# The last 512 tokens of a three-way maximum product: plain products replaced by Strassen's on halves of 256 tokens

### What does this kernel compute?

```python
def sm_attn(qq, kk, vv): ...            # softmax(scale * qq @ kk.T) @ vv
x = sm_attn(q, packed, packed)          # packed = sm_attn(p, k, v); 8 x 576 = 4608 tokens, 512 features
h = x @ w_in                            # 512 -> 1024
solu = h * softmax(h)
x = layernorm(solu) * g_ln @ w_out      # 1024 -> 512
# third stage, where the change acts (float32 in and out):
h = np.maximum(np.maximum(x @ w1, x @ w2), x @ w3)   # [4608, 512] @ [512, 768]
out = h @ w_out2                                     # [4608, 768] @ [768, 512]
```

### What does the change do?

The last 512 tokens become a fifth span with halves of 256 tokens in place of 512: `plain_group` and what belongs to it on the other engines are gone, and the seven products run there with 256 columns. Slot loads of that span carry seven operands instead of four. The operand A21, which no product uses alone, is no longer split or stored. Output tiles of the last span stay four.

```diff
-FOUR = TOKENS // (2 * BLK)
-TPF = 2 * TPB
+HALVES = (512, 512, 512, 512, 256)
+SPANS = len(HALVES)
+SPAN_TILES = tuple(2 * n // P for n in HALVES)
+FIRST_TILE = tuple(itertools.accumulate((0, *SPAN_TILES[:-1])))
...
             def load_slot(g):
-                t, s = divmod(g, GROUPS)
                 if g >= RING:
                     sp.wait_ge(g_filled, group_end(g - RING))
-                if t < FOUR:
-                    dst, src = slots[g % RING][:, :, :, :, :], w_dram[s][:, 1:8]
-                else:
-                    dst, src = slots[g % RING][:, 0:4, :, :, :], w_dram[s][:, 0:4]
...
+                sp.dma_start(slots[g % RING][:, :, :, :, :].rearrange("p o e k n -> p (o e k n)").bitcast(F32),
+                             w_dram[g % GROUPS][:, 1:8].rearrange("p o e k n -> p (o e k n)")).then_inc(slot_loaded[g % RING], 16)
...
-                pool.tensor_scalar(stage[:, 0:4, 0, :, :], raw, 1.0, None, ALU.mult).then_inc(weight_hi, 1)
+                plain = raw[:, 1:4]
+                pool.tensor_scalar(stage[:, 1:4, 0, :, :], plain, 1.0, None, ALU.mult).then_inc(weight_hi, 1)
...
-                pool.dma_start(w_dram[s][:, 0:4], stage[:, 0:4, :, :, :].bitcast(F32)).then_inc(w_stored[0], 16)
+                pool.dma_start(w_dram[s][:, 1:4], stage[:, 1:4, :, :, :].bitcast(F32)).then_inc(w_stored[0], 16)
...
             def group(g):
                 t, s = divmod(g, GROUPS)
-                w = slots[g % RING]
+                w, cols = slots[g % RING], slice(0, HALVES[t])
...
                         for e, (i, j) in enumerate(PASSES):
-                            last = pe.matmul(ps[:, group_bank(g, k), :], w[:, a - 1, i, kk, :], ys[:, b, j, kk, :],
+                            last = pe.matmul(ps[:, group_bank(g, k), cols], w[:, a - 1, i, kk, :], ys[:, b, j, kk, cols],
...
-            def plain_group(g):
-                s = g - GROUPS * FOUR
-                w = slots[g % RING]
...
-            for t in range(FOUR):
+            for t in range(SPANS):
                 for s in range(GROUPS):
                     group(GROUPS * t + s)
-                outputs(t, TPF)
-            for s in range(GROUPS):
-                plain_group(GROUPS * FOUR + s)
-            outputs(FOUR, TPB)
+                outputs(t)
...
             def copy_first(g):
...
-                copy(firsts[g % 2][:, :], ps[:, group_bank(g, 0), :]).then_inc(first_copied, 1)
+                n = HALVES[g // GROUPS]
+                copy(firsts[g % 2][:, 0:n], ps[:, group_bank(g, 0), 0:n]).then_inc(first_copied, 1)
```

More of the change, by code:

```diff
@@ L12 @@
+import itertools
 import concourse.bass as bass
@@ L121, in packed_attention_ffn @@
     y_raw_base = cursor[0]
-    y_raw = place("y_raw", [P, 2, 2, BLK])
+    y_raw = place("y_raw", [P, 2, 2 * BLK])
     u_base = cursor[0]
@@ L412, in group_end @@
     def group_end(g):
-        return FILLS * g + FILLS if g < GROUPS * FOUR else FILLS * GROUPS * FOUR + 2 * (g - GROUPS * FOUR) + 2
+        return FILLS * g + FILLS
     def best_count(g):
@@ L419, in best_copies, with out_bank @@
     def best_copies(g):
-        q = g // 3
-        return q + 1 if g < GROUPS * FOUR else 2 * (q + 1) - MH * FOUR
+        return g // 3 + 1
     def group_bank(g, k):
         return 4 * (g % 2) + k
-    def out_bank(n):
-        t, j = divmod(n, TPF)
+    def out_bank(t, j):
         return 4 * ((GROUPS * t + GROUPS + j // 4) % 2) + j % 4
@@ L509, in load_y @@
             def load_y(t, kk):
[L510 to L515, removed]
+                cols = slice(FIRST_TILE[t] * P, (FIRST_TILE[t] + SPAN_TILES[t]) * P)
+                src = y_dram.rearrange("p (h k) n -> p k h n", h=2)[:, kk, :, cols]
+                sp.dma_start(y_raw[:, :, 0:2 * HALVES[t]], src).then_inc(y_loaded, 16)
             def load_slot(g):
-                t, s = divmod(g, GROUPS)
                 if g >= RING:
                     sp.wait_ge(g_filled, group_end(g - RING))
-                if t < FOUR:
-                    dst, src = slots[g % RING][:, :, :, :, :], w_dram[s][:, 1:8]
-                else:
-                    dst, src = slots[g % RING][:, 0:4, :, :, :], w_dram[s][:, 0:4]
-                sp.dma_start(dst.rearrange("p o e k n -> p (o e k n)").bitcast(F32),
-                             src.rearrange("p o e k n -> p (o e k n)")).then_inc(slot_loaded[g % RING], 16)
+                sp.dma_start(slots[g % RING][:, :, :, :, :].rearrange("p o e k n -> p (o e k n)").bitcast(F32),
+                             w_dram[g % GROUPS][:, 1:8].rearrange("p o e k n -> p (o e k n)")).then_inc(slot_loaded[g % RING], 16)
             out_v = out.rearrange("(n p) d -> n p d", p=P)
@@ L565, in _ @@
             load_slot(2)
-            for t in range(FOUR):
-                sp.wait_ge(y_split, 2 * Y_PARTS * (t + 1))
-                if t < FOUR - 1:
+            for t in range(SPANS):
+                if t < SPANS - 1:
+                    sp.wait_ge(y_split, 2 * Y_PARTS * (t + 1))
                     load_y(t + 1, 0)
-                else:
-                    load_last_y()
                 for s in range(GROUPS):
[L574 to L577, removed]
+                    if GROUPS * t + s + RING < GROUPS * SPANS:
+                        load_slot(GROUPS * t + s + RING)
+                for j in range(SPAN_TILES[t]):
+                    store_out(FIRST_TILE[t] + j)
+                    if j == 1 and t < SPANS - 1:
                         sp.wait_ge(y_split, 2 * Y_PARTS * (t + 1) + Y_PARTS)
                         load_y(t + 1, 1)
[L581 to L584, removed]
             for i in range(2):
@@ L638, in split_operands @@
                     pool.wait_ge(w_stored[0], 16 * s)
-                pool.tensor_scalar(stage[:, 0:4, 0, :, :], raw, 1.0, None, ALU.mult).then_inc(weight_hi, 1)
+                plain = raw[:, 1:4]
+                pool.tensor_scalar(stage[:, 1:4, 0, :, :], plain, 1.0, None, ALU.mult).then_inc(weight_hi, 1)
                 pool.wait_ge(weight_hi, n + 1)
-                pool.tensor_tensor(stage[:, 0:4, 1, :, :], raw, stage[:, 0:4, 0, :, :].bitcast(F32), ALU.subtract)\
+                pool.tensor_tensor(stage[:, 1:4, 1, :, :], plain, stage[:, 1:4, 0, :, :].bitcast(F32), ALU.subtract)\
                     .then_inc(weight_split, 1)
                 wait_alone(pool, weight_split, n + 1)
-                pool.dma_start(w_dram[s][:, 0:4], stage[:, 0:4, :, :, :].bitcast(F32)).then_inc(w_stored[0], 16)
+                pool.dma_start(w_dram[s][:, 1:4], stage[:, 1:4, :, :, :].bitcast(F32)).then_inc(w_stored[0], 16)
                 if n + 2 < GROUPS:
@@ L1171, in group @@
                 if t > 0 and s < 2:
-                    pe.wait_ge(o2_copied, TPF * (t - 1) + TPB * (s + 1))
+                    pe.wait_ge(o2_copied, FIRST_TILE[t - 1] + min(TPB * (s + 1), SPAN_TILES[t - 1]))
                 if g == 0:
@@ L1196, in group, with down2 @@
                     last.then_inc(g_filled, 1)
-            def plain_group(g):
-                s = g - GROUPS * FOUR
-                w = slots[g % RING]
[L1201 to L1222, removed]
+            def down2(t, j, chunks):
                 for c in chunks:
                     for e, (a, z) in enumerate(PASSES):
-                        last = pe.matmul(ps[:, out_bank(n), :], h2[a][:, c, j * P:(j + 1) * P],
+                        last = pe.matmul(ps[:, out_bank(t, j), :], h2[a][:, c, j * P:(j + 1) * P],
                                          w_out2_s[z][:, c, :], start=(c == 0 and e == 0),
@@ L1229, in down2, with outputs @@
                     last.then_inc(o2_filled, 1)
-            def outputs(t, tiles):
+            def outputs(t):
                 early = [c for c in range(K2) if c % MH < MH - 1]
                 late = [c for c in range(K2) if c % MH == MH - 1]
-                parts = 4 if t < FOUR else 2
                 base = 4 * MH * t
[L1237 to L1258, removed]
+                pe.wait_ge(h2_split, base + 4 * (MH - 1))
+                pe.wait_ge(c12_ready, GROUPS * (t + 1) - 1)
+                down2(t, 0, early)
+                down2(t, 1, early)
+                pe.wait_ge(h2_split, base + 4 * (MH - 1) + 2)
+                down2(t, 0, late)
+                down2(t, 1, late)
+                for j in range(2, SPAN_TILES[t]):
+                    if j == HALVES[t] // P:
+                        pe.wait_ge(h2_split, base + 4 * MH)
+                    down2(t, j, early + late)
+            for t in range(SPANS):
                 for s in range(GROUPS):
                     group(GROUPS * t + s)
-                outputs(t, TPF)
-            for s in range(GROUPS):
-                plain_group(GROUPS * FOUR + s)
-            outputs(FOUR, TPB)
+                outputs(t)
         @block.scalar
@@ L1494, in hi_y @@
             def hi_y(t, kk):
-                half = 2 * t + kk
+                half, n = 2 * t + kk, HALVES[t]
                 act.wait_ge(y_loaded, 16 * half + 16)
@@ L1503, in hi_y @@
```

(153 more changed lines are left out.)

### Where does the old version spend its time?

One profiled execution on the slowest core, in us unless ns is written; L12 is line 12 of the kernel. 1 busy time (PEld: TensorE's weight loads), 2 busy tenths in 40 slices (PEclk: granted clock), 3 DMA queues, 4 the chain that ended last, 5 costly groups with the idle time before them and its releaser, 6 DMA issues.

```text
span 1010.8 us, 14967 instructions
## 1 busy us (share of the span) xinstructions
PE 990.9 (98%) x6026; PEld 795.0 (79%) x6026; DVE 586.7 (58%) x959; ACT 359.1 (36%) x601; POOL 273.8 (27%) x230
## 2 busy tenths in 40 slices
PE   6999999999999999999999999999999999999998
PEld 5656668878887887878888888888888888888887
DVE  2788889665675766664655635673456635553121
ACT  5888763343342442343221422224122332123111
POOL 0377782739859992600000000000000000000000
PEclk9999999999999999999999999999999999999999
DMA  9999616436636571236565345543554535532341
GB/s 302 391 324 325 257 70 256 170 116 241 252 131 232 193 314 54 93 120 269 216 218 175 127 169 206 194 171 131 182 214 164 194 112 212 179 124 94 119 162 42
DMA packets 49764, 189.85 MB, mean 188 GB/s; under 512 B 9888, under 2 KB 9888, under 8 KB 39328
## 3 DMA queue, kind: packets, MB, share of 16 engines
q1 hardware_dynamic: 43472, 153.89, 42.7%
q0 software_dynamic: 6224, 35.00, 9.2%
HBM read 141.30 MB, written 47.58 MB: 187 GB/s over the span
## 4 chain that ended last, share of the span: by engine, by line
PE 85%; DVE 6%; POOL 3%; issue 3%; ACT 2%; DMA 1%; SPq 0%; ACTq 0%; POOLq 0%
PE ps L1193 29%; PE ps L801 27%; PE ps L1225 15%; PE ps L1216 5%; PE ps L1095 3%; PE ps L815 1%; PE ps L911 1%; DVE h_lo L1623 1%; PE ps L1011 1%; DVE spot L1940 1%; DVE spot L1931 1%; PE ps L861 1%; POOL a L696 1%; DMA p_raw<-in_p_dram 1%; PE ps L960 1%
## 5 line engine op out<-in xcount | busy, mean ns | idle before, releaser
L1193 PE MATMUL ps<-ys,slot 128*128 128x512 f32 x1512 | 345.7, 390 | 0.5
L1193 PEld LDWEIGHTS ps<-ys,slot 128*128 128x128 f32 x1512 | 283.2, 188 | 62.5 <-ACT spot L1270 3.9
L1931 DVE TENSOR_TENSOR spot<-ps,spot 128x512 f32<-128x512 f32 x108 | 74.2, 687 | 104.1 <-PE ps L1193 75.1
L1270 ACT ACTIVATE spot<-ps 128x512 f32<-128x512 f32 x90 | 52.8, 595 | 207.8 <-PE ps L1193 196.8
L801 PE MATMUL ps<-ln_lo,w_out_s_hi 128*128 128x512 f32 x280 | 109.2, 390 | 0.0
L801 PE MATMUL ps<-ln_hi,w_out_s_hi 128*128 128x512 f32 x280 | 109.0, 389 | 0.0
L801 PE MATMUL ps<-ln_hi,w_out_s_lo 128*128 128x512 f32 x280 | 109.0, 389 | 0.0
L1225 PE MATMUL ps<-w_out_s_lo,h_hi 128*128 128x512 f32 x216 | 84.0, 389 | 0.0
L1225 PE MATMUL ps<-w_out_s_hi,h_hi 128*128 128x512 f32 x216 | 84.0, 389 | 0.0
L1225 PE MATMUL ps<-w_out_s_hi,h_lo 128*128 128x512 f32 x216 | 84.0, 389 | 0.0
L1436 ACT ACTIVATE u<-ps,neg_max 128x1024 f32<-128x1024 f32 x36 | 40.2, 1117 | 110.7 <-DVE neg_max L1789 110.7
(11 more groups left out here) (163 smaller groups left out, 1501.6 us busy)
## 6 DMA issues: line engine op xcount, KB each, us to landing
slot<-w_operands SPq DMA_DIRECT2D x36, 1792.0 KB, 7.3
w_operands<-stage POOLq DMA_DIRECT2D x18, 1024.0 KB, 4.9
v_raw<-in_v_dram SPq DMA_DIRECT2D x8, 1152.0 KB, 7.1
q_raw<-in_q_dram SPq DMA_DIRECT2D x32, 288.0 KB, 5.6
y_features<-yst SPq DMA_DIRECT2D x9, 1024.0 KB, 5.1
y_raw<-y_features SPq DMA_DIRECT2D x9, 1024.0 KB, 5.4
out_dram<-spot SPq DMA_DIRECT2D x36, 256.0 KB, 2.0
slot<-w_operands SPq DMA_DIRECT2D x9, 1024.0 KB, 5.1
```

The costliest lines, as they stand in the source:

```text
L1193: last = pe.matmul(ps[:, group_bank(g, k), :], w[:, a - 1, i, kk, :], ys[:, b, j, kk, :], start=n < 4 and kk == 0 and e == 0, stop=kk == K ...
L1270: return act.activation(dst, src, ACT.Copy)
L1931: dve.tensor_tensor(dst[:, :], a, b, op).then_inc(ready, 1)
```

### What were the times without the change?

| | |
|---|---|
| time, median of 3 | 1013.47 us |
| profiled execution, its own time | 1012.55 us |
| its span | 1010.8 us |
| TensorE matmuls busy | 990.9 us, 98% |
| TensorE weight loads busy | 795.0 us, 79% |
| VectorE / ScalarE / GpSimd busy | 58% / 36% / 27% |
| granted TensorE clock | 0.9 or more in every slice, 1.00 over the span |
| share of the chain that ended last | PE 85%, of it L1193 29%, L1216 5%, L1225 15% |
| load of one slot (seven operands), issue to landing | 1792 KB, 7.3 us |
| load of one slot (four operands, last 512 tokens) | 1024 KB, 5.1 us |

### What was predicted before the run?

TensorE was taken to bound the kernel where the change acts: 44.6 us of matmuls plus 1.6 us of stall less the old 49.0 us gives -2.8 us, hence 1010.6 us, range 1008.4 to 1014.0.

### Did it help?

The kernel needs nearly the same time, 0.2% less.

| | before | changed |
|---|---|---|
| time, median of 19 runs each | 1013.21 us (1012.18 to 1013.9) | 1011.05 us (1009.92 to 1014.39) |
| ratio, 95% interval | | 0.998 (0.9973 to 0.9986) |
| profiled execution, its own time / span | 1012.55 / 1010.8 us | 1009.92 / 1008.1 us |
| TensorE matmuls, weight loads busy | 990.9, 795.0 us | 988.1, 800.0 us |
| VectorE / ScalarE / GpSimd busy | 58% / 36% / 27% | 61% / 36% / 26% |

What follows compares the result with a forecast made beforehand.

Steps and rivals of the forecast that it cites:

- The sum hangs on the start-to-start time of a 256-column matmul: Plain products of the last 512 tokens: 378 matmuls at an estimated 0.118 us make 44.6 us, 4.4 us saved.
- The load takes about 0.11 us and the rest of its recorded 188 ns overlaps: Weight load beneath each 256-column matmul: not halved, read as 0.11 us of load and a tail that overlaps.
- The strongest way to the other side: A load must complete its 188 ns before the next matmul: 71 us, 22 us more, time 1035.5 us; slower given 0.17.
- About 1.6 us of stall at two places: Third group of each three: VectorE and ScalarE take about 4.1 us against five products of 3.5 us, 0.6 to 1.0 us each.
- Slot loads just fit: Slot loads, 7.3 us to landing with three slots, just fit groups of 5 us.
- What GpSimd no longer does waited on nobody: Nobody waited on what GpSimd no longer splits or stores; no saving was counted for it.

### Why the time fell by 2.2 us, and what the prediction had right and wrong

The main cause: in the last 512 tokens TensorE is the bound, and Strassen's products need an eighth fewer columns there, in 1.75 times as many matmuls. 216 matmuls of 512 columns at 0.2267 us (48.96 us) became 378 of 256 columns at 0.120 us (45.36 us), 3.60 us less; two stops of TensorE, each behind a row of operations of VectorE and ScalarE, gave 1.38 us back. Together that is 46.74 us for 48.96, 2.22 us less, and the kernel's medians differ by 2.16 us (1013.21 to 1011.05, ratio 0.998, interval 0.9973 to 0.9986).

The 3.60 us split further. Between 256 and 512 columns the time from start to start grows by 0.1067 us, 256 columns at 2.4 GHz (granted clock 1.00 in this stage), and 0.0133 us a matmul are left over: 512 / 2400 + 0.0133 = 0.2267 and 256 / 2400 + 0.0133 = 0.120. With the plain products cut into other widths, matmuls of 320 and 384 columns followed each other at 0.147 and 0.173 us, which is what this law gives. Fewer columns bring 5.76 us, and 162 more matmuls take 2.16 back. With the old plain products merely cut into twice as many matmuls of 256 columns the stage took 51.83 us in place of 48.96 and the kernel 1.0031 of its time: the fixed part alone, and the same 0.120 us, so nothing around the new stage inflates it.

- "The sum hangs on the start-to-start time of a 256-column matmul": this is so, and that time is the term that was mis-sized, if little. The forecast took 0.118 us, an estimate without a working, a little above half of the 512-column time (0.1135) and above the load (0.11); it is 0.120, which over 378 matmuls is 0.76 us of the forecast 4.4 us that did not come. What the estimate lacked is a term for the 0.0133 us that each matmul costs whatever its columns: it has to be kept whole when the columns are halved.
- "The load takes about 0.11 us and the rest of its recorded 188 ns overlaps": borne out as a floor. With the plain products cut into matmuls of 320 and 192, or of 384 and 128 columns, the loads of the 192- and 128-column ones followed each other at 0.112 us, while they were recorded at 190 ns each. That this floor is the load itself and not another least time of a load and matmul pair is not shown. The strongest way to the other side, loads that must end before the next matmul and a stage of 71 us, did not happen: it took 46.74 us. But the margin is thin, 0.120 against 0.112.
- "About 1.6 us of stall at two places": the places and the mechanism were right, and 1.38 us was measured. The way through VectorE and ScalarE took 4.0 us (4.1 forecast), against five products of 3.6 us (3.5 forecast). The match is in part luck. VectorE's operation with 256 elements took 421 ns, as forecast from the slope between wider ones, but nine of 421 ns and two of ScalarE's (0.42 and 0.37 us) add up to 4.6 us and not to 4.1; the way is shorter since VectorE's operations start 0.34 us apart. And the idle time of a stop was 0.43 us, below the forecast 0.6 to 1.0; the other 0.26 us, at the two ends of the idle time, had no term.
- "Slot loads just fit": they did, by the waits, though not at the 7.3 us that was forecast. They took 9.0 us to landing (median) in this stage at up to 93% busy DMA engines, and TensorE waited for none.
- "What GpSimd no longer does waited on nobody": right. With the operand A21 split and stored again the kernel took 1011.15 us against 1011.02, and from one and the same operation, before GpSimd begins on the operands, to the last 512 tokens it is 803.5 us with that work and 803.6 without.
- The total of 1010.6 us lies 0.45 us below the measured 1011.05, within the range of 1008.4 to 1014.0, and its errors partly cancel: the matmuls saved 0.8 us less than forecast, the stops cost 0.2 us less, and the kernel before, in more executions, took 0.26 us less than the 1013.47 that it was counted from. The chance of 0.58 on faster by over 0.2% was near a coin's toss, and the measured ratio of 0.998 lies on that line, with its interval on both sides.

One reason given after the result fell. The two stops end with a copy by ScalarE, and it seemed that ScalarE's order made them. With that copy moved ahead of ScalarE's last high part of the kept maximum the kernel took 1010.70 us against 1011.02, no difference that stands out of the spread, and the stage gained only 0.40 us: TensorE stopped one product later, for VectorE's sum. Behind both stands the row of VectorE's operations in the third group of each three, with ScalarE's high part in it. Whether less work there would bring the rest, 46.34 - 45.36 = 0.98 us, was not tried.

The Trainium skill, in "TensorE: Matmul & The Clock Gate", section "LDWEIGHTS (loading the stationary operand)", has a load take its columns over 1.2 ns, which is 107 ns for 128 columns as an estimate by its figure. The floor of 0.112 us found here agrees with it to within 5 ns, which speaks for the load as the floor without showing it, and the recorded duration of 188 to 192 ns does not measure it.

The same page, section "Back-to-back issue gap", gives N / 2.4 + 2.5 ns for the gap of an isolated matmul and has the spacing in a stream of load and matmul pairs set by both. By the isolated formula the stage's matmuls would take 378 x 0.1092 = 41.3 us as an estimate. This case's trace shows 45.36 us without the stops, so the measured 13.3 ns in place of 2.5 decides.

### What carries over to other kernels?

Price a narrower matmul as a fixed part plus its columns, both solved from measured pitches, and never as a fraction of the wide one; then compare the result with the floor of a load and matmul pair, which is read from where short ones stand behind each other and not from a load's recorded duration. When products shrink, VectorE's work between them shrinks less (421 ns for 687, 61%, where the matmul went to 53%), so a hand-off that was just hidden comes out. The engine named at the end of a stop is the last to be seen: follow the chain further back before changing its order. And where two profiled executions differ by some tenths of a microsecond, look for the first place where they differ before giving the change the credit: here it lay at 138 us, ahead of anything that the change touches.

### What did the runs show of the hardware?

- A float32r pair of weight load and matmul follows the last at 13.3 ns plus columns at 2.4 GHz for 256, 320, 384 and 512 columns (0.120, 0.147, 0.173 and 0.2267 us), and no faster than 0.112 us for 192 and 128 columns.
- Weight loads of 128 columns recorded at 190 ns followed each other at 0.112 us, twelve in a row. In the stage of 256-column matmuls they were busy 17.79 of 18.01 us, and still followed each other at 0.120 us, above that floor.
- A stop of TensorE cost more than its idle time: 0.43 us idle, 0.69 us in all.
- Slot loads at 350 GB/s, 93% of the DMA engines' time, left the pitch of the matmuls beside them as it was, within 0.001 us by count: 15.38 us for 126 matmuls is 126 x 0.120 and the 0.26 us at the ends of a stop.
